# Attention in one block of nine key tiles a head, with three score slots in PSUM

**Trace summary.** How to read it: one execution, slowest core, us unless ns; L and a number is a source line. 1 busy time by engine, 2 the same in 40 slices (tenths; PEclk the granted TensorE clock), 3 DMA queues, 4 the chain that set the end, 5 groups by cost and what they waited for, 6 DMA issues and landing times.

```text
span 911.4 us, 18127 instructions
## 1 busy us (share of the span) xinstructions
PE 885.8 (97%) x7220; PEld 719.1 (79%) x7220; DVE 548.5 (60%) x971; ACT 470.3 (52%) x1017; POOL 386.3 (42%) x269
## 2 busy tenths in 40 slices
PE   6889999999999999999999999999999999999997
PEld 4567667676666666666999999999999999999833
DVE  7888888888888888855654433434443433443423
ACT  4687787877777777676543322232332322322302
POOL 3979999999999999997000000000000000000000
PEclk9999999999999999999999999999999999999999
DMA  7112112222212211303320000200000000476998
GB/s 235 51 67 79 37 70 79 79 80 79 78 54 80 79 51 56 97 1 117 116 70 1 1 1 1 93 1 1 1 1 1 1 1 1 164 235 226 309 363 298
DMA packets 47828, 76.42 MB, mean 84 GB/s; under 512 B 3584, under 2 KB 33408, under 8 KB 47744
## 3 DMA queue, kind: packets, MB, share of 16 engines
q1 hardware_dynamic: 47744, 75.26, 24.7%
HBM read 70.53 MB, written 4.72 MB: 83 GB/s over the span
## 4 chain that ended last, share of the span: by engine, by line
PE 55%; issue 25%; POOL 16%; DVE 2%; ACT 1%; DMA 0%; POOLq 0%; ACTq 0%
POOL acc L1574 10%; PE psum L701 8%; PE psum L702 7%; PE psum L683 7%; PE psum L684 7%; PE psum L703 7%; PE psum L685 7%; POOL acc_early L1574 5%; PE psum L851 2%; PE psum L828 2%; PE psum L630 1%; DVE mx L1203 1%; PE psum L875 1%; PE psum L741 1%; PE psum L721 1%
## 5 line engine op out<-in xcount | busy, mean ns | idle before, releaser
L965 ACT ACTIVATE pt<-psum 128x576 f32<-128x576 f32 x288 | 174.4, 650 | 75.6 <-PE psum L617 74.8
L1203 DVE TENSOR_REDUCE mx<-psum 128x1 f32<-128x512 f32 x256 | 162.3, 677 | 49.7 <-PE psum L580 49.3
L630 PE MATMUL psum<-pt,vs 128*64 128x288 f32 x1152 | 155.0, 414 | 0.0
L1574 POOL TENSOR_TENSOR acc<-acc,pt 128x576 f32<-128x576 f32 x94 | 149.1, 1586 | 0.3 <-ACT pt L965 0.3
L1119 ACT ACTIVATE gf<-psum 128x384 f32<-128x384 f32 x96 | 47.3, 492 | 192.2 <-PE psum L685 191.6
L1407 DVE TENSOR_SCALAR gf<-gf 128x384 f32<-128x384 f32 x96 | 34.5, 360 | 185.5 <-ACT gf L1119 185.5
L701 PE MATMUL psum<-gh,W 128*128 128x384 f32 x384 | 131.4, 342 | 0.0
L702 PE MATMUL psum<-gl,W 128*128 128x384 f32 x384 | 128.4, 334 | 0.0
L703 PE MATMUL psum<-gh,W 128*128 128x384 f32 x384 | 128.4, 334 | 0.0
L683 PE MATMUL psum<-xh,W 128*128 128x384 f32 x384 | 128.4, 334 | 0.0
L685 PE MATMUL psum<-xh,W 128*128 128x384 f32 x384 | 128.3, 334 | 0.0
(11 more groups left out here) (173 smaller groups left out, 2062.9 us busy)
## 6 DMA issues: line engine op xcount, KB each, us to landing
ring<-in_w SPq DMA_DIRECT2D x62, 512.0 KB, 5.9
vs<-in_v SPq DMA_DIRECT2D x16, 576.0 KB, 3.9
kraw<-in_kT SPq DMA_DIRECT2D x15, 576.0 KB, 3.7
qraw<-in_qT SPq DMA_DIRECT2D x15, 576.0 KB, 4.8
out<-ob SPq DMA_DIRECT2D x18, 256.0 KB, 3.2
wst<-in_w_in SPq DMA_DIRECT2D x16, 256.0 KB, 2.8
wst<-in_w_out SPq DMA_DIRECT2D x16, 256.0 KB, 3.1
spare_half<-in_w SPq DMA_DIRECT2D x2, 512.0 KB, 8.0
```

Source lines behind the costliest of these rows:

```text
L630: ins = mm(psum[64 * s:64 * s + 64, O_BANK, 0:HALF], vs[:, p % NB, s, kt * D:(kt + 1) * D], pt[:, i % NPT, s, :], start=(kt == 0), stop=(k ...
L965: act.activation(pt[:, i % NPT, :, :], t_pair(("T", h, kt))[:, :, 0:HALF], ACT.Exp, scale=SCALE)\
L1203: dve.tensor_reduce(mx[:, b, u // 2, s, u % 2:u % 2 + 1], bank, AX.X, ALU.max).then_inc(s_red, 1)
L1574: pool.tensor_tensor(to, one, other, ALU.add).then_inc(s_acc, 1)
```

**Old kernel.**

| | us |
|---|---|
| median of 3 runs (lowest, highest) | 913.54 (912.93, 913.86) |
| span of the profiled execution | 911.4 |
| PE busy | 885.8 (97%) |
| DVE busy | 548.5 (60%) |
| ACT busy | 470.3 (52%) |
| POOL busy | 386.3 (42%) |
| products of the last block of attention begin | 429.89 |

**Task.**

```python
q: (4, 8, 1152, 64); k, v likewise; x = attention output, (2304, 512)
def _attn_ref(q, k, v):
    q_pool = q.reshape(B, H, S // 2, 2, D).mean(axis=3)      # 576 queries a head
    scores = (1.0 / np.sqrt(D)) * np.matmul(q_pool, k.transpose(0, 1, 3, 2))
    scores = scores - np.max(scores, axis=-1, keepdims=True)
    attn = np.exp(scores)
    attn = attn / (np.sum(attn, axis=-1, keepdims=True) + 1e-09)
    return np.matmul(attn, v).astype(np.float32)

def _moe_ref(x, w_in, w_out):                                # 512 -> 2048 -> 512
    h = x @ w_in
    g = np.where(h > 0.0, h, np.exp(np.minimum(h, 0.0)) - 1.0)
    return (g @ w_out).astype(np.float32)

def _moe2_ref(x, phi, w1, w2):                               # 8 experts of 4 slots
    logits = x @ phi
    d = softmax of logits over tokens; c = softmax of logits over slots
    slot_out[e] = np.maximum((d.T @ x)[e] @ w1[e], 0.0) @ w2[e]
    return (c @ slot_out).astype(np.float32)
```

**Change tried.**

- A block makes all nine score tiles, in three slots of two PSUM banks; behind them two units, then all nine product tiles of the same block, then the sums of the block before, then the units of the last queries.
- Products go to a bank of the slot that the next block uses third, sums to the other bank of it. Units go in pairs of banks (6, 7), or in a score slot, and VectorE reduces both heads of a unit in one instruction.
- GpSimd adds eight tiles (seven additions); the ninth tile goes into the sums on TensorE, with four more matrix products.
- ScalarE copies the product unnormalized to x and the sums to a staging tile. The sums go to DRAM; once for each 8 blocks they are loaded as a 128-partition tile, inverted and stored; the inverses are loaded spread over partitions and VectorE multiplies each chunk of x with them, in two parts. For the last two chunks this happens in the dense layer's second chunk.
- Of the first five weight pieces two are split at the end of block 30 and three behind block 31. Rounding of keys and queries and the copies of the rows of maxima move behind the nine exponentials.

```diff
-    LAST_ADDED = 4
+    NADD, LAST_NADD = 7, 4
...
-    T_SLOTS, R_BANKS, O_BANK = ((0, 1), (2, 3)), (4, 5, 6), 7
+    SLOTS, R_PAIR = ((0, 1), (2, 3), (4, 5)), (6, 7)
...
+            units = {0: (p + 1, 2), 3: (p + 1, 3), 6: (p + 1, 4)}
         else:
+            units = {3: (p + 1, 7), 6: (p + 1, 8)}
...
+            units = ((p + 1, 5), (p + 1, 6))
+        else:
+            units = ((p + 2, 0), (p + 2, 1))
+        return [unit for unit in units if unit[0] < NP]
+    def units_within(h, kt):
+        return {3: [(1, 3)], 6: [(1, 4)]}.get(kt, []) if h == 0 else []
+    def last_units(h):
+        p = h // 2 + 1
+        return [(p, LAST_KEYS), (p, LAST_QUERIES)] if h % 2 == 0 and p < NP else []
+    def slot_of(h, kt):
+        return SLOTS[(2 + kt - h) % 3]
+    def o_bank(h):
+        return slot_of(h, 7)[0]
+    def sum_bank(h):
+        return slot_of(h + 1, 7)[1] if h < NH - 1 else H_BANKS[0]
...
+    def inverse_for(c):
+        if c < 4:
+            return wst[:, :, :, :].rearrange("p a b n -> p (a b n)")[:, c % 2 * PB * CH:(c % 2 + 1) * PB * CH]\
+                .rearrange("p (t n) -> p t n", t=PB)
+        return x[:, c - 4, :, :]
...
+        def store_sums(h):
+            sp.wait_ge(s_sum, h + 1)
+            sp.dma_start(sums_out[4 * h:4 * h + 4, :],
+                         sums_st[0:P:32, h % 2, :]).then_inc(d_sums[h % 2], 16)
+        def load_totals(b):
+            for k in range(2):
+                sp.wait_ge(d_sums[k], 16 * PB * (b + 1))
+            rows_of = sums_out[8 * PB * b:8 * PB * (b + 1), :].rearrange("r c -> (r c)")
+            sp.dma_start(totals[:, :], rows_of.rearrange("(p n) -> p n", p=P)).then_inc(d_totals, 16)
+        def store_inverse(b):
+            sp.wait_ge(s_rec, b + 1)
+            rows_of = inverse_out[8 * PB * b:8 * PB * (b + 1), :].rearrange("r c -> (r c)")
+            sp.dma_start(rows_of.rearrange("(p n) -> p n", p=P), totals[:, :]).then_inc(d_inverse, 16)
...
+        def spread_inverse(c):
+            sp.wait_ge(d_inverse, 16 * (batch_of(c) + 1))
+            if c >= 4:
+                sp.wait_ge(s_xl, 2)
+            elif c >= 2:
+                sp.wait_ge(s_xn, c - 1)
+            flat = inverse_out.rearrange("r c -> (r c)")
+            for s, tokens, first, n in inverse_pieces(c):
+                of = flat.rearrange("(o g w) -> o g w", o=1, w=2 * SQ)[:, first // (2 * SQ):first // (2 * SQ) + PB,
+                                                                     first % (2 * SQ):first % (2 * SQ) + n]
+                sp.dma_start(inverse_for(c)[64 * s:64 * s + 64, :, tokens], of.broadcast_to([64, PB, n]))\
+                  .then_inc(d_spread[c], 16)
...
+                sp.wait_ge(s_xn, 4)
+                for f in range(NST):
+                    load_weights(f)
+            if h:
+                store_sums(h - 1)
+            b = h // 8 - 1
+            if h >= 8 and h % 8 == 0:
+                load_totals(b)
+            if h >= 8 and h % 8 == 1:
+                store_inverse(b)
+            for c in range(4):
+                if h == (10, 18, 19, 26)[c]:
+                    spread_inverse(c)
+        for f in range(NST, NF):
+            sp.wait_ge(s_wl, f - NST + 1)
+            load_weights(f)
+            if f == 8:
+                store_sums(NH - 1)
+            if f == 9:
+                load_totals(NBATCH - 1)
+        store_inverse(NBATCH - 1)
+        for c in range(4, NCH):
+            spread_inverse(c)
...
-        def sums(h, o):
-            by_pool = LAST_ADDED if h == NH - 1 else KT - 1
-            pe.wait_ge(s_acc, (KT - 1) * h + by_pool)
+        def sums(h):
+            o = psum[:, sum_bank(h), :]
+            by_pool = LAST_NADD if h == NH - 1 else NADD
+            pe.wait_ge(s_acc, NADD * h + by_pool)
             for n in range(4):
                 queries = slice(n % 2 * QUARTER, (n % 2 + 1) * QUARTER)
-                ins = mm(o[32 * n:32 * n + 32, 0:QUARTER], ones[:, 0:32], acc[:, h % 2, n // 2, queries], start=True,
-                         stop=(by_pool == KT - 1))
+                ins = mm(o[32 * n:32 * n + 32, 0:QUARTER], ones[:, 0:32], acc[:, h % 2, n // 2, queries], start=True, stop=False)
             for kt in range(by_pool + 1, KT):
                 for n in range(4):
                     queries = slice(n % 2 * QUARTER, (n % 2 + 1) * QUARTER)
                     ins = mm(o[32 * n:32 * n + 32, 0:QUARTER], ones[:, 0:32], pt[:, (KT * h + kt) % NPT, n // 2, queries],
                              start=False, stop=(kt == KT - 1))
             if h < NH - 1:
-                ins.then_inc(s_Sf, 1)
+                ins.then_inc(s_SUM, 1)
             else:
                 ins.then_inc(s_H, 1)
...
-            if t_free(item):
-                pe.wait_ge(*t_free(item))
+            if kt >= 3:
+                pe.wait_ge(s_exp, KT * h + kt - 2)
+            elif h == 0:
+                pe.wait_ge(s_red, len(FIRST_UNITS) - 2 + kt + 1)
+            elif kt == 0:
+                pe.wait_ge(s_exp, KT * h)
+            elif kt == 1:
+                if units_behind(h - 1):
+                    pe.wait_ge(s_red, red_at[units_behind(h - 1)[0]])
+            else:
+                pe.wait_ge(s_o, h)
+                if h >= 2:
+                    pe.wait_ge(s_sum, h - 1)
+                if last_units(h - 1):
+                    pe.wait_ge(s_red, red_at[last_units(h - 1)[0]])
...
+        def times_v(h):
             p = h // 2
-            for kt in kts:
+            if h % 2 == 0:
+                pe.wait_ge(d_v[p % NB], 16 * (p // NB + 1))
+            pe.wait_ge(s_exp, KT * h + KT - 1)
+            for kt in range(KT):
                 i = KT * h + kt
+                for unit in units_within(h, kt):
+                    max_unit(unit)
                 pe.wait_ge(s_exp, i + 1)
-                if kt == 0:
-                    if h % 2 == 0:
-                        pe.wait_ge(d_v[p % NB], 16 * (p // NB + 1))
-                    if h:
-                        pe.wait_ge(s_o, h)
                 for s in range(2):
-                    ins = mm(psum[64 * s:64 * s + 64, O_BANK, 0:HALF], vs[:, p % NB, s, kt * D:(kt + 1) * D],
+                    ins = mm(psum[64 * s:64 * s + 64, o_bank(h), 0:HALF], vs[:, p % NB, s, kt * D:(kt + 1) * D],
                              pt[:, i % NPT, s, :], start=(kt == 0), stop=(kt == KT - 1))
                 ins.then_inc(s_pv, 1)
...
+            for kt in range(KT):
+                for unit in units_before(h, kt):
+                    if unit == (0, 6):
+                        pe.wait_ge(s_red, len(FIRST_UNITS) - 2)
+                    max_unit(unit)
+                if (h, kt) == (0, 0):
+                    keep_on(9)
+                scores(h, kt)
+            for unit in units_behind(h):
+                if unit_place[unit] == AT_SLOT:
+                    pe.wait_ge(s_exp, KT * h + 7)
+                max_unit(unit)
+            times_v(h)
+            if h:
+                sums(h - 1)
+            for unit in last_units(h):
+                max_unit(unit)
...
-               .then_inc(s_exp, 1)
+                h_old, kt_old = divmod(i - NPT, KT)
+                act.wait_ge(s_pv, i - NPT + 1)
+                if kt_old <= NADD:
+                    act.wait_ge(s_acc, NADD * h_old + ADDED_AT[kt_old])
+                else:
+                    act.wait_ge(s_SUM, h_old + 1)
+            act.activation(pt[:, i % NPT, :, :], t_pair(h, kt)[:, :, 0:HALF], ACT.Exp, scale=SCALE).then_inc(s_exp, 1)
+        def read_products(h):
+            act.wait_ge(s_pv, KT * (h + 1))
+            for tokens, to in x_pieces(h):
+                ins = act.copy(to, psum[:, o_bank(h), tokens])
+            ins.then_inc(s_o, 1)
         def read_sums(h):
             if h < NH - 1:
-                act.wait_ge(s_Sf, n_f[("SUM", h)] + 1)
+                act.wait_ge(s_SUM, h + 1)
+                if last_units(h + 1):
+                    act.wait_ge(s_Sf, n_f[last_units(h + 1)[0]])
             else:
                 act.wait_ge(s_H, h_at[("SUM", h)] + 1)
-            if h:
-                act.wait_ge(s_o, h)
-            bank = r_bank(("SUM", h)) if h < NH - 1 else h_bank(("SUM", h))
-            act.copy(rinv[:, 0:QUARTER], bank[:, 0:QUARTER]).then_inc(s_sum, 1)
-        def spread_reciprocals(h):
-            act.wait_ge(s_rec, h + 1)
-            first, second = slice(0, QUARTER), slice(QUARTER, HALF)
-            for s in range(2):
-                for part in range(2):
-                    act.copy(rinv[64 * s + 32 * part:64 * s + 32 * part + 32, second],
-                             rinv[64 * s + 32:64 * s + 64, first]).then_inc(s_spread, 1)
-            act.wait_ge(s_spread, 6 * h + 4)
-            for s in range(2):
-                act.copy(rinv[64 * s + 32:64 * s + 64, first], rinv[64 * s:64 * s + 32, first]).then_inc(s_spread, 1)
-        def read_last_products():
-            act.wait_ge(s_pv, KT * NH)
-            (tokens, to), = x_pieces(NH - 1)
```

(207 more changed lines are left out.)

234 lines of the change are left out of this document (104 added, 130 removed).

**Estimate beforehand.** The prediction took GpSimd's additions to bound attention, then TensorE at 11.6 us a block against 12.6. 913.5 - 31 (31 blocks x 1.0 us) + 3 (border stall) = 885.5; it predicted 886 us, range 875 to 904.

**Effect.** Run time went down by 2.5%.

The changed kernel takes 890.85 us (median of 4 runs, 890.43 to 891.23) against 913.58 us before: 22.7 us less, ratio 0.975 with a 95% interval of 0.9737 to 0.9764. The profiled execution has a span of 889.1 us against 911.4.

The account below looks back on a forecast made before the run.

Parts of the forecast that it names:

- GpSimd sets the 12.6 us of a block: Attention: GpSimd's eight additions at 1.56 us give the block's period, 12.5 us; seven take 10.9 us, so GpSimd stops limiting.
- TensorE is then next, 11.6 us a block: Attention after the change: TensorE's tiles, products, sums, units and a 0.1 us wait set 11.6 us a block against 12.6.
- The third slot removes most of the waits for ScalarE: Attention's score tiles: a third score slot removes most of the waits for ScalarE, 16.8 us in the profiled heads.
- 31 blocks x 1.0 us = 31 us: Attention as a whole: 31 heads, each 1.0 us shorter, take 31 us off.
- A stall of 3 us at the border: Border to the hidden layer: three weight pieces split after the last head, VectorE 1.9 us each, add a 3 us stall.
- A stall of 1.5 us at each block's start and end would make it slower: Attention: products no longer lagging half a head could make the period 13 us, the time 930 us; slower given 0.07.

**Why the sum came near and its first step was wrong.**

**The main cause.** A block here is nine score tiles, nine product tiles and the sums for half of the queries of a head pair; a slot is the pair of PSUM banks that a score tile is written to and that ScalarE's exponential reads; units are the extra score products for the row maxima. The gain needs TensorE's third score slot. With the whole change made but TensorE held to the waits of two slots, the kernel took 927.5 us; with three it takes 890.9 us, and the kernel before took 913.6 us. With two slots, TensorE fills both and then waits for an exponential. In the run held to two slots tiles came every 0.77 us: 1.54 us for two, of which the tile itself is 0.53, its exponential 0.65, and 0.36 us are left for handing the slot over and back. With three slots nine tiles and five units take 6.13 us instead of 7.15 us in the kernel before. This 1.02 us covers the 0.96 us that this block became shorter; its products gain 0.17 us, its sums cost 0.23 us more.

All else in the change does not pay without the slot: at two slots it is 14 us slower than the old order. Part of that is the ninth tile's sums (7.3 us when moved alone). Another part, as I read the waits, is that nine tiles in a row meet the slots' wait more often than five and four with products between: 86 waits of a score tile for ScalarE in 250 us, 25.3 us in all, against 45 waits and 16.8 us in 300 us of the kernel before. What the pairs of maxima and the shared banks give is room in PSUM for that slot. The slot alone in the old order was not tried, since all eight banks were taken there; nor was it tried how much each other part is worth once the slot is there.

**"GpSimd sets the 12.6 us of a block": wrong.** This step read 140.72 busy us of 150 as a limit. With the one addition moved to TensorE in the kernel before, the time rose from 913.5 to 920.7 us; with it left out altogether it was 912.5 us and the blocks kept their 12.21 and 12.97 us. And in the new order GpSimd made all eight additions in blocks of 11.87 us. The trace had the answer: in 18 blocks (162 score tiles) of the kernel before, no engine's wait was put down to GpSimd, while GpSimd waited itself, and so did ScalarE and TensorE for each other:

```profile
ACT pt L965 <- PE psum L617: 42.0, 90, 1.0
...
POOL acc_early L1574 <- ACT pt L965: 11.9, 18, 1.0
PEld psum L609 <- ACT pt L965: 11.0, 36, 0.4
```

(who waited for whom: us in all, times, longest). ScalarE waited for TensorE 90 times, about once for two tiles, and TensorE for ScalarE 36 times, twice a block, each time briefly; the run held to two slots shows that such waits come from too few slots. GpSimd, busy for 94% with nobody waiting for it, was a second limit close behind, not the limit. The period of 12.5 us agreed with 8 x 1.56 us only because the 1.56 us was the block's period divided by eight, idle time included. Busy time alone gives 140.72 / 96 x 8 = 11.7 us.

**"TensorE is then next, 11.6 us a block": right in kind, 0.35 us short.** Measured are 11.95 us, and TensorE had been first already. Nine tiles take 4.8 us, products 4.51 us and sums 0.62 us, where I had 4.9, 4.7 (less 0.2 to 0.4 for one product group fewer) and about 0.8. Two terms were too small. The units take about 1.7 us a block, not 1.4: (6.13 - 9 x 0.53) = 1.36 us, and the last keys' and queries' units, 0.77 us (274.78 to 275.55), come on top once in two blocks. And the wait at the third tile was put at 0.1 us a block; it is 1.14 us from the second tile to the third against 0.53, thus 0.3 us a block. It stands behind VectorE's reductions, a long one of 1.23 us ahead of the short one that the tile needs (after the change, DVE; the third tile begins at 277.20):

```profile
275.66 1.23 DVE L1279 TENSOR_REDUCE mx<-psum 128x2 f32<-128x1024 f32 x1 [0.36 <-PE psum L653]
276.81 0.28 DVE L1286 TENSOR_REDUCE mx<-psum 128x1 f32<-128x128 f32 x1
```

With the short reduction put first the wait vanished and the mean block was 11.65 us. That this meets the 11.6 us of the forecast is luck in part: the wait is then nothing where the forecast had 0.1, and the units are still 0.3 us above it.

**"The third slot removes most of the waits for ScalarE": right,** and it was the source of the steady gain, not a second term beside GpSimd's: they are gone from the score tiles' first line.

**"31 blocks x 1.0 us = 31 us": 27.2 us.** Steady blocks gave 31 x 0.65 = 20 us, and about 7 us more came in the first and last blocks. The forecast was 28 us less in all, 22.7 us were measured, and that it came so near is luck in part: two errors went against each other. Counted from the first score tile of a block (PE), the first six blocks became 2.4 us shorter (80.90 to 78.53), the next 22 blocks 13.2 us, and the last four with what follows them 11.7 us (57.51 to 45.80). One thing merely moves time from the last to the first: products lagged one block before, so a block's products, 4.6 us, now lie in the first block and no longer behind the last. Without this shift the first six blocks gave 7.0 us and the last four 7.1, where steady ones give 3.9 and 2.6. In the last ones the splitting of weights stood between exponentials on ScalarE before; there one score tile waited 1.48 us for it, and behind that wait TensorE's clock fell, so that the 20 products of a group took 4.04 us instead of 2.57 (before, PEld, PE and a stretch):

```profile
404.43 0.18 PEld L609 LDWEIGHTS psum<-nmT,onesel 64*128 64x128 f32 x1 [1.48 <-ACT pt L965]
...
405.92 4.04 PE L630 MATMUL psum<-pt,vs 128*64 128x288 f32 x20
```

```profile
404.00:410.00 6.00, 5.57 (x40) 3.22 (x44) 5.42 (x3) 3.88 (x6) 5.40 (x4) 0.72 0.01 3
```

A mean clock of 0.72 of full over 6 us costs about 0.28 x 6 = 1.7 us. After the change neither the wait nor the low clock is there. What made the first blocks gain more was not tried.

**"A stall of 3 us at the border": 4.9 us.** The stall itself was 3.28 us, but not by VectorE's 1.9 us a piece. That figure was a mean of splits beside GpSimd's additions (about 2.4 us) and splits without them (1.22 us). At the border GpSimd was idle and a split took 1.23 us; ScalarE waited 2.5 us for two late transfers (1.76 and 0.75). The rest, about 1.6 us, was TensorE's clock: behind the gap its products began 0.32 us apart (418.26, 418.58, 418.90) instead of 0.17, the level of 1.2 GHz instead of 2.4. The mean clock of 0.86 over 12 us says the same: 0.14 x 12 = 1.7 us. With the pieces fetched and split earlier, and the reductions reordered (879.4 us together), the stall and the low clock both disappeared and 5.2 us came back behind attention. The Trainium skill, "TensorE: Matmul & The Clock Gate", in Part 1, says that the clock gate goes by how busy the engine has been recently and knows a half and a full rate only; by that rule a forecast that expects a stall on TensorE must ask for a clock term as well. The trace agrees in both kernels: the clock was at the lower level behind this gap and behind the wait of 1.48 us in the kernel before, and full in steady blocks after the change, whose waits were 0.6 us. Not every wait of that size lowers it: with only one addition moved to TensorE in the kernel before, TensorE's matmuls stood still for 1.25 us at the same kind of place, as they did before, and the clock stayed full.

**"A stall of 1.5 us at each block's start and end would make it slower" did not come.** The stall at the third tile is 0.6 us once in two blocks.

**What busy shares hid.** In the 18 blocks PE was busy 226.65 of 226.79 us before and 211.93 of 215.12 us after: the faster kernel looks less busy. PEld rose from 156.65 (69%) to 158.63 us (74%). The Trainium skill, "Trainium Kernel Development and Optimization", under Best Practices, says to judge how near TensorE is to its limit by its useful work and the share of its weight loads, not by matmul busy time, and that regular bubbles can mean that PSUM ran out. The traces agree with both: a busy share of 99.9% hid the slots' waits, 0.88 us in one block's score part, and a third slot removed them.

**What to carry to other kernels.**

Before an engine is called the limit by its busy share, look in the list of waits for somebody who waits for it; if nobody does, a saving on it may be worth nothing, as an eighth of GpSimd's work was here (1 us of 913). When a producer and a consumer of similar pace (0.53 and 0.65 us) share two buffers and each waits for the other often and briefly, try a third buffer; here it paid to give up banks elsewhere for it. When work is moved behind the last block, check both its transfer and TensorE's clock: here a gap of 3.3 us cost 4.9.

**What the runs showed of the hardware.**

- VectorE's split of a weight piece (128x1024, two inputs in SBUF) took about 2.4 us while GpSimd was adding (2.47 us for the one at 414.87 in the kernel before) and 1.22 us when GpSimd was idle. With the change made and eight additions left on GpSimd, its additions beside such instructions of VectorE took 2.39 to 2.94 us against 1.40 us alone. The Trainium skill, "SBUF — State Buffer", section "SBUF: two separate sides", says that such an instruction of VectorE and one of GpSimd that reads SBUF take a shared pair of ports in turn, each for its whole length; the lengthened times agree with it.
- One reduction over two banks (128x1024) took 1.22 us where two over one bank took 2 x 0.68 us: starting an instruction less saved 0.14 us. VectorE was not the limit, so no gain can be put to it.
- The ninth tile's four products for the sums (eight weight loads of 32 columns in the trace) cost TensorE 0.25 us a block.
- TensorE's clock fell to its lower level in two places, at a cost of about 1.7 us each: behind a wait of 1.48 us of the weight loads (1.25 us of the matmuls), (mean clock 0.72 from 404 to 410 us of the kernel before), and behind a gap of 3.28 us (0.86 from 412 to 424 us after the change). A gap of 1.25 us of the matmuls in another run, with one addition moved to TensorE, left it full, and so did the waits of 0.6 us in steady blocks.
